# Attention over query blocks in the order 0, 4, 2, 5, 3, 1, output rows of blocks 4 and 5 first

## Chip, core and metric

One core of a Trainium2 chip runs the whole program. The metric is the device time in microseconds, as the median of the runs. TensorE does matrix products, VectorE, ScalarE and GpSimd work element by element, and SyncE only issues DMAs here.

## What is computed

Three stages, one behind the other: a decaying linear attention, a mixture of experts over 8 experts, and a second mixture over four attention experts. The change touches the third alone:

```
B, S, D, E, Hd = (2, 768, 512, 4, 64)
logits = x @ w_gate                       # the best two of four experts weigh in, w
for e in range(E):
    q, k, v = x @ wq[e], x @ wk[e], x @ wv[e]
    scores = scale * (q @ k.transpose(0, 2, 1))
    scores = np.where(causal, -1e9, scores)
    a = softmax(scores)
    ye = a @ v @ wo[e]
    out += mask[..., None] * w[:, :, kk:kk + 1] * ye
```

## The kernel before

**Tiling.** Each of the two batches makes one **pass** of the loop over `b`. Its 768 rows are C = 6 query blocks of 128; block qb looks at the key blocks 0 to qb, since the mask is causal. The four experts are two pairs (`pr`), in each pair `par` 0 and 1. That makes 24 units n: pair n // 12, block `QB_ORDER[n // 2 % 6]`, parity n % 2. Blocks 0 to 3 are called small here, 4 and 5 large. Two units of one block and pair are p = n // 2, from 0 to 11.

**A unit's way.** S(n), `scores(n)`, are the matmuls of queries and keys on TensorE (lines 1310 to 1314) into one of PSUM banks 0 to 3, a large unit into two of them; `score_after` says after which unit's exponential a bank is free. VectorE takes the row maximum (L1046), ScalarE the exponential and its sum (L686), VectorE two small steps to the reciprocal (L1052, L1054), and GpSimd scales the rows by it (L499). T(n), `turn_att(n)`, transposes the unit's qb + 1 blocks on TensorE (L1328) into bank 4 (a) or bank 5 (b): a small unit uses b where n is even and a where it is odd, a large one three blocks in a and the others in b. ScalarE copies bank 4 out (`copy_a`, L698), VectorE bank 5 (`copy_b`, L1064). The next turn into a bank waits for the copy of the one before. W(p), `weighted_values(p)`, multiplies both turned units with the values (L1343) and adds up in bank 6 for blocks 0 to 3 (half 0), in bank 7 for blocks 4 and 5 (half 1).

**Halves.** When the last block of a half is finished for a pair, ScalarE writes its rounded part (`av_high`, avh, L704) and VectorE the rest (`av_low`, avl, L1070). The first W of the next pair in this half waits for avl before it overwrites the bank. An output row block, `rows_out(t)` on TensorE (L1359 to L1361, six matmuls of 512 columns), needs avh and avl of both pairs. ScalarE copies it to one of three buffers (L710), SyncE stores it.

**Order.** All queues are written by hand and taken in order. TensorE's step n is: S(n); at steps 1 and 3 a projection of the second pair; T(n - 4); where n is even from 6 on, W(n / 2 - 3). ScalarE's step n is the exponential of n, `copy_a(n - 3)`, and `av_high` where it is due; VectorE's step is the maximum of n, at steps 3 and 5 a low part of the second pair's queries (`projected_low`, L1020, and W(0) waits for the last), the reciprocals of the pair before, `copy_b(n - 4)`, `av_low`. GpSimd goes through the units and, in the first pass, scales a block of rows of the next batch behind every other one (L505). In step 28 one row block of the output (EARLY = 1) lies ahead of the last W; the other five follow, in the first pass with the turns of the next batch's rows (L1250) between them. The line numbers are those of the kernel before; in the changed one the same statements stand one line lower, from `rows_out` on TensorE on two.

Of the kernel before, what the change touches and what calls it, by code (L numbers as in the profile page):

```python
# [13 lines left out]
P = 128  # L14
# [4 lines left out]
C = S // P  # L19
# [15 lines left out]
OUTS = 3  # L35
LAG = 4
# [65 lines left out]
def rows(ap, start, n):  # L102
    return ap[bass.ds(start, n), :]


def build_kernel(nc, qT, kT, kR, vR, wgate, w1, w2, w2nd, wo, decay, small, out):
# [3 lines left out]
    with ExitStack() as ctx:  # L110
# [70 lines left out]
        osb = sb("osb", [P, OUTS, D])  # L181
# [32 lines left out]
        bank = ctx.enter_context(nc.psum_tensor("bank", [P, 8, 512], F32))  # L214
# [48 lines left out]
        o_done, o_ready = sem("o_done"), sem("o_ready")  # L263
        stored = [sem(f"stored{s}") for s in range(OUTS)]
# [12 lines left out]


        UNITS = E2 * C
        QB_ORDER = (0, 1, 2, 3, 4, 5)  # L280
        EARLY = 1
        PROJECT_AT = (-1, -1, 1, 3)
        LOW_AT = (-1, -1, 3, 5)
        RECIP_AT = 2
# [1 line left out]
        def unit(n):  # L286
            return n // (2 * C), QB_ORDER[n // 2 % C], n % 2

# [56 lines left out]
        def half_done(half):  # L345

            return max(i for i, qb in enumerate(QB_ORDER) if qb // 4 == half) + 1

# [7 lines left out]
        def _(sp):  # L356
# [65 lines left out]
            with sp.Fori(0, B) as b:  # L422

                for pr in range(PR):
                    for keys, ready in ((kh, qkh_ready), (kl, qkl_ready)):
                        sp.wait_ge(ready, 16 * b + parts_written(4 * pr + 1))
                        for par in range(2):
                            sp.dma_start(keys[half_rows(1 - par), 2 * pr + par, :].bitcast(F32),
                                         keys[half_rows(par), 2 * pr + par, :].bitcast(F32)).then_inc(keys_in[pr], 16)
                for t in range(C):  # L430
                    sp.wait_ge(o_ready, C * b + t + 1)
                    sp.dma_start(rows(out, (C * b + t) * P, P), osb[:, t % OUTS, :]).then_inc(stored[t % OUTS], 16)
            for s in range(OUTS):
                sp.wait_ge(stored[s], 16 + 16 * NB // OUTS)

# [657 lines left out]
        def _(pe):  # L1093
# [119 lines left out]
            with pe.Fori(0, E) as e:  # L1213
                tb = pe.value_load(r_col(R_TB + e), min_val=0, max_val=MAX_TILES - 1)
                nt = pe.value_load(r_col(R_NT + e), min_val=1, max_val=MAXT)
                with pe.Fori(0, nt) as j:
# [3 lines left out]
                    for fb in range(FB):  # L1220
                        at = slice(fb * P, (fb + 1) * P)
                        to = bank[:, fb // 2, (fb % 2) * TW:(fb % 2) * TW + TILE]
# [9 lines left out]
                    for th in range(TH):  # L1232
                        at = slice(th * P, (th + 1) * P)
                        to = bank[:, 6 + th, :]
# [39 lines left out]
            with pe.Fori(0, B) as b:  # L1274
# [56 lines left out]
                def weighted_values(p):  # L1331
                    pr, qb, _ = unit(2 * p)
                    pe.wait_ge(attT_a_ready, TURNS * b + turns_a(2 * p + 1))
                    pe.wait_ge(attT_b_ready, TURNS * b + turns_b(2 * p + 1))
                    if p == 0:
                        pe.wait_ge(qkl_ready, 16 * b + 16)
                    if pr and p % C == half_begun(qb // 4):

                        pe.wait_ge(avl_ready, 2 * PR * b + 2 * (pr - 1) + half_order.index(qb // 4) + 1)
                    for kb in range(qb + 1):  # L1340
                        for par in range(2):
                            e = 2 * pr + par
                            last = pe.matmul(bank[par * HD:(par + 1) * HD, 6 + qb // 4, qb % 4 * P:(qb % 4 + 1) * P],  # L1343
                                             vg[:, kb, e * HD2:(e + 1) * HD2], attT[:, p % 3, par, kb, :],
                                             start=(kb == 0), stop=(kb == qb), skip_group_check=True)
                    last.then_inc(av_done, 1)

                def rows_out(t):
                    if t == 0:
                        pe.wait_ge(exp_done, UNITS * (b + 1))  # L1350
                        pe.wait_ge(avl_ready, 2 * PR * (b + 1) - 1)
                    if t == 4:
                        pe.wait_ge(avl_ready, 2 * PR * (b + 1))
                    if t >= 4:
                        pe.wait_ge(o_ready, C * b + t - 3)
                    to = bank[:, t % 4, :]
                    at = slice(t * P, (t + 1) * P)
                    for pr in range(PR):
                        pe.matmul(to, avh[:, pr, at], woh[:, pr, :], start=(pr == 0), stop=False)  # L1359
                        pe.matmul(to, avh[:, pr, at], wol[:, pr, :], start=False, stop=False)  # L1360
                        last = pe.matmul(to, avl[:, pr, at], woh[:, pr, :], start=False, stop=(pr == PR - 1))  # L1361
                    last.then_inc(o_done, 1)

                for n in range(UNITS + LAG + 1):
                    if n < UNITS:
                        scores(n)
                    for i in range(4):
                        if PROJECT_AT[i] == n:
                            project(4 + i)
                    m = n - LAG  # L1370
                    if 0 <= m < UNITS:
                        turn_att(m)
                    if n == UNITS + LAG:
                        for t in range(EARLY):
                            rows_out(t)
                    if m >= 2 and m % 2 == 0:
                        weighted_values(m // 2 - 1)

                with pe.If(b < B - 1):
                    for t in range(C + 2):  # L1380
# [39 lines left out]
```

## Time and profile before

| | us |
|---|---|
| median of 3 runs | 441.63 |
| lowest and highest | 440.08, 442.58 |
| the profiled execution's own time | 441.96 |
| its span in the profile | 440.4 |
| first pass, S(0) to W(11) | 307.2 to 353.2 |
| second pass, S(0) to W(11) | 384.0 to 430.0 |
| TensorE busy in the span | 400.6 (91%) |

The span runs from the first to the last instruction in the profile, and the run's own time has 1.6 us more around it. Between the passes lie the rest of the output rows, the turns of the next batch and its projections; behind the second the other five row blocks, their copy and the last store. A record of the profile gives an instruction's start and length; "idle before" is how long its engine had nothing to do ahead of it, with the engine that released it.

### The profile page before, as it was taken

What the parts mean: (1) busy time and instruction counts of PE and PEld (TensorE: products, weight loads), DVE (VectorE), ACT (ScalarE), POOL (GpSimd) and SP (SyncE); (2) the same over time, 40 slices, a digit from 0 to 9 for tenths busy, and PEclk for the clock granted to TensorE, in tenths of its full rate; (3) what the DMA queues carried; (4) which work ended last, traced back from release to release, by engine and by line L of the source; (5) the groups of instructions that cost most, each with busy time, mean ns of one, the idle gap of its engine ahead of it and who ended that gap; (6) DMA issues with size and microseconds to landing.
All of it is one profiled execution on the core that took longest, in us unless ns stands there. A gap on an engine that the chain in (4) does not pass through costs nothing.

```text
span 440.4 us, 9525 instructions
## 1 busy us (share of the span) xinstructions
PE 400.6 (91%) x3224; PEld 357.2 (81%) x3225; DVE 250.3 (57%) x483; ACT 230.3 (52%) x502; POOL 79.0 (18%) x100
## 2 busy tenths in 40 slices
PE   6999995397999999999999996599899899989987
PEld 5888783296999999999989895499787789978875
DVE  1576778775474746464646454335877441586740
ACT  4866665154464646464646462135666452466643
POOL 1011112011010101010000000730288300025330
PEclk9999998589999999999999999599999999999999
DMA  8958795777877776767767921542200030220003
GB/s 267 347 187 278 248 392 185 243 254 244 287 260 248 262 258 237 279 240 264 250 202 267 328 102 45 150 137 74 71 1 2 2 115 29 71 71 0 0 0 143
DMA packets 32354, 77.55 MB, mean 176 GB/s; under 512 B 3834, under 2 KB 4090, under 8 KB 32330
## 3 DMA queue, kind: packets, MB, share of 16 engines
q1 hardware_dynamic: 25642, 58.28, 39.2%
q0 software_dynamic: 4224, 14.68, 9.7%
q10 hardware_dynamic: 2464, 4.27, 2.7%
q8 instruction: 14, 0.23, 0.2%
q14 instruction: 10, 0.08, 0.1%
HBM read 56.18 MB, written 17.89 MB: 168 GB/s over the span
## 4 chain that ended last, share of the span: by engine, by line
PE 74%; issue 10%; DMA 7%; POOL 2%; DVE 2%; ACT 2%; SPq 1%; POOLq 1%; ACTq 0%; DVEq 0%
PE bank L1239 7%; PE bank L1240 7%; PE bank L1241 7%; PE bank L1226 6%; PE bank L1224 6%; PE bank L1225 6%; PE bank L1343 5%; PE bank L1328 5%; PE bank L1310 3%; PE bank L1314 3%; PE bank L1285 3%; PE bank L1284 3%; PE bank L1286 3%; POOL tokens_by_expert L448 2%; DMA tokens_by_expert<-zero 2%
## 5 line engine op out<-in xcount | busy, mean ns | idle before, releaser
L1224 PE MATMUL bank<-xh,w1h 128*128 128x240 f32 x256 | 71.1, 278 | 0.9 <-DVE xl L904 0.9
L1225 PE MATMUL bank<-xl,w1h 128*128 128x240 f32 x256 | 70.9, 277 | 0.0
L1226 PE MATMUL bank<-xh,w1l 128*128 128x240 f32 x256 | 70.8, 277 | 0.0
L898 DVE TENSOR_TENSOR w2l<-raw,w2h 128x1024 fp32r<-128x1024 f32 x32 | 37.2, 1221 | 42.7 <-ACT w2h L582 42.6
L582 ACT ACTIVATE w2h<-raw 128x1024 fp32r<-128x1024 f32 x32 | 31.7, 1051 | 47.8 <-PE bank L1241 45.7
L1239 PE MATMUL bank<-w2h,hh 128*128 128x512 f32 x128 | 50.6, 395 | 0.0
L1224 PEld LDWEIGHTS bank<-xh,w1h 128*128 128x128 f32 x256 | 49.4, 193 | 1.3 <-DVE xl L904 1.0
L499 POOL TENSOR_SCALAR att<-att,stat,mixw 128x128 f32<-128x128 f32 (+5 forms) x48 | 34.1, 719 | 88.9 <-DVE stat L1054 88.9
L1240 PE MATMUL bank<-w2l,hh 128*128 128x512 f32 x128 | 49.9, 390 | 0.0
L1241 PE MATMUL bank<-w2h,hl 128*128 128x512 f32 x128 | 49.8, 389 | 0.0
L1225 PEld LDWEIGHTS bank<-xl,w1h 128*128 128x128 f32 x256 | 49.4, 193 | 0.3
L1226 PEld LDWEIGHTS bank<-xh,w1l 128*128 128x128 f32 x256 | 49.4, 193 | 0.0
L898 DVE TENSOR_TENSOR w1l<-raw,w1h 128x1024 fp32r<-128x1024 f32 x32 | 37.0, 1219 | 0.6
L1046 DVE TENSOR_REDUCE stat<-bank 128x1 f32<-128x128 f32 (+5 forms) x48 | 29.5, 622 | 12.2 <-PE bank L1314 11.8
L686 ACT ACTIVATE att<-bank,stat 128x128 f32<-128x128 f32 (+5 forms) x48 | 30.4, 634 | 11.1 <-DVE stat L1046 10.8
L947 DVE SCALAR_TENSOR_TENSOR hl<-bank,hh 128x480 fp32r<-128x480 f32 x32 | 20.1, 655 | 27.5 <-ACT hh L623 27.5
L623 ACT ACTIVATE hh<-bank 128x480 fp32r<-128x480 f32 x32 | 17.4, 571 | 28.3 <-PE bank L1226 23.7
L1328 PE MATMUL bank<-cst,att 128*128 128x128 f32 x168 | 26.9, 277 | 4.9 <-ACT attT L698 3.3
L582 ACT ACTIVATE w1h<-raw 128x1024 fp32r<-128x1024 f32 x32 | 31.3, 1065 | 0.0
L456 POOL DMA_DIRECT2D xr<-tokens_by_expert x8 | 5.8, 728 | 127.9 <-PE bank L1203 115.0
L1241 PEld LDWEIGHTS bank<-w2h,hl 128*128 128x128 f32 x128 | 24.0, 188 | 5.1
L1239 PEld LDWEIGHTS bank<-w2h,hh 128*128 128x128 f32 x128 | 24.0, 188 | 4.8
(161 smaller groups left out, 863.3 us busy)
## 6 DMA issues: line engine op xcount, KB each, us to landing
raw<-in_w SPq DMA_DIRECT2D x64, 512.0 KB, 6.2
tokens_by_expert<-zero POOLq DMA_DIRECT2D x8, 512.0 KB, 6.5
xr<-tokens_by_expert POOLq DMA_DIRECT2D x8, 512.0 KB, 4.2
kt_in<-in_kT SPq DMA_DIRECT2D x12, 256.0 KB, 4.9
q_in<-in_qT SPq DMA_DIRECT2D x12, 256.0 KB, 3.5
out<-osb SPq DMA_DIRECT2D x12, 256.0 KB, 2.0
outputs_by_expert<-zero SPq DMA_DIRECT2D x6, 480.0 KB
v_in<-in_vR SPq DMA_DIRECT2D x11, 256.0 KB, 4.2
```

The source lines that it names most:

```text
L499: pool.tensor_scalar(att_rows(n), att_rows(n), stat[:, qb, 6 + par:7 + par], mixw[:, qb, e:e + 1], ALU.mult, ALU.mult).then_inc(att_ready, 1)
L582: act.activation(dst, raw[:, q, :], ACT.Copy).then_inc(w_hi, 1)
L686: act.activation(att_rows(n), scores_psum(n, (qb + 1) * P), ACT.Exp, bias=stat[:, qb, par:par + 1], accum_out=stat[:, qb, 2 + par:3 + par] ...
L898: dve.tensor_tensor(part(low), raw[:, q, :], part(high).bitcast(F32), ALU.subtract).then_inc(w_lo, 1)
L1046: dve.reduce_max(stat[:, qb, par:par + 1], psum, AX.X, negate=True).then_inc(rowmax_ready, 1)
L1224: pe.matmul(to, w1h[:, dc, at], xh[:, dc, 0:TILE], start=(dc == 0), stop=False)
L1225: pe.matmul(to, w1h[:, dc, at], xl[:, dc, 0:TILE], start=False, stop=False)
L1226: last = pe.matmul(to, w1l[:, dc, at], xh[:, dc, 0:TILE], start=False, stop=(dc == DC - 1))
L1239: pe.matmul(to, hh[:, fb, at], w2h[:, fb, :], start=(fb == 0), stop=False)
L1240: pe.matmul(to, hh[:, fb, at], w2l[:, fb, :], start=False, stop=False)
L1241: last = pe.matmul(to, hl[:, fb, at], w2h[:, fb, :], start=False, stop=(fb == FB - 1))
L1328: last = pe.transpose(bank[:, to, i * P:(i + 1) * P], att_rows(n)[:, kb * P:(kb + 1) * P], ident)
```

## The change

The blocks are taken in the order 0, 4, 2, 5, 3, 1 in both pairs of experts. The output row blocks are projected in the order 4, 5, 0, 1, 2, 3 (`ROWS_ORDER`), and two of them (EARLY = 2) lie within the unit steps: number 0 in step 27, ahead of T(23), number 1 in step 28, behind the last W. Number 0 waits for half 1 of both pairs, number 2 for half 0. All indices that count (banks, buffers, semaphores) go by the place k in the order; only the rows go by t. `half_order`, `score_after` and the places of `av_high` and `av_low` are worked out from the order: half 1 is now finished at the fourth block and half 0 at the sixth.

```diff
-        QB_ORDER = (0, 1, 2, 3, 4, 5)
-        EARLY = 1
+        QB_ORDER = (0, 4, 2, 5, 3, 1)
+        ROWS_ORDER = (4, 5, 0, 1, 2, 3)
+        EARLY = 2
...
-                def rows_out(t):
-                    if t == 0:
+                def rows_out(k):
+                    t = ROWS_ORDER[k]
+                    if k == 0:
                         pe.wait_ge(exp_done, UNITS * (b + 1))
                         pe.wait_ge(avl_ready, 2 * PR * (b + 1) - 1)
-                    if t == 4:
+                    if k == 2:
                         pe.wait_ge(avl_ready, 2 * PR * (b + 1))
-                    if t >= 4:
-                        pe.wait_ge(o_ready, C * b + t - 3)
-                    to = bank[:, t % 4, :]
+                    if k >= 4:
+                        pe.wait_ge(o_ready, C * b + k - 3)
+                    to = bank[:, k % 4, :]
...
                     m = n - LAG
+                    if n == UNITS + LAG - 1:
+                        rows_out(0)
                     if 0 <= m < UNITS:
                         turn_att(m)
-                    if n == UNITS + LAG:
-                        for t in range(EARLY):
-                            rows_out(t)
                     if m >= 2 and m % 2 == 0:
                         weighted_values(m // 2 - 1)
+                    if n == UNITS + LAG:
+                        rows_out(1)
```

SyncE stores the row blocks in the same new order.

**Where it shows, 1: from the first pair of experts to the second.** In these rows `attT` is a copy of a turned unit, `avh` the read-out of a half (128x512 is half 0), `att,stat` an exponential. ScalarE before, half 0 of the first pair in step 13:

```order
L698 ACTIVATE attT<-bank 128x384 [waits av_done]
L703 REGISTER_ALU
L704 ACTIVATE avh<-bank 128x512 [waits av_done]
L685 REGISTER_ALU
L686 ACTIVATE att,stat<-bank,stat 128x256 [waits rowmax_ready]
L695 REGISTER_ALU
L698 ACTIVATE attT<-bank 128x384 [waits av_done,turned_a]
```

ScalarE now, half 0 of the first pair in step 17, behind the copy of T(14):

```order
L687 ACTIVATE att,stat<-bank,stat 128x384 [waits rowmax_ready]
L696 REGISTER_ALU
L698 REGISTER_ALU [waits turned_a]
L699 ACTIVATE attT<-bank 128x384 [waits av_done]
L704 REGISTER_ALU
L705 ACTIVATE avh<-bank 128x512 [waits av_done]
L686 REGISTER_ALU
```

TensorE before, step 18: T(14), a turn of two blocks, and W(6), which waits for `avl_ready`:

```order
L1326 REGISTER_ALU [waits att_ready]
L1328 MATMUL bank<-cst,att 128x128 [waits attT_b_ready]
L1328 MATMUL bank<-cst,att 128x128
L1339 ISA [waits attT_b_ready,attT_a_ready]
L1343 MATMUL bank<-attT,vg 64x128 [waits avl_ready]
L1343 MATMUL bank<-attT,vg 64x128
L1302 REGISTER_ALU
L1310 MATMUL bank<-kh,qhl 128x512 [waits exp_done]
```

TensorE now, step 18: T(14), a turn of five blocks, and W(6):

```order
L1327 REGISTER_ALU [waits att_ready]
L1329 MATMUL bank<-cst,att 128x128 [waits attT_a_ready]
L1329 MATMUL bank<-cst,att 128x128 x2
L1329 MATMUL bank<-cst,att 128x128 [waits attT_b_ready]
L1329 MATMUL bank<-cst,att 128x128
L1340 ISA [waits attT_b_ready,attT_a_ready]
L1344 MATMUL bank<-attT,vg 64x128 [waits avl_ready]
L1344 MATMUL bank<-attT,vg 64x128
L1303 REGISTER_ALU
L1311 MATMUL bank<-kh,qhl 128x512 [waits exp_done]
```

The read-out of half 0 has moved from step 13, behind the copy of T(10), to step 17, behind the copy of T(14); W(6) stands right behind T(14) in TensorE's queue, now as before.

**Where it shows, 2: the end of a pass.** TensorE before, from the last turn T(23) to W(11):

```order
L1328 MATMUL bank<-cst,att 128x128 [waits attT_b_ready]
L1328 MATMUL bank<-cst,att 128x128 x2
L1350 ISA
L1351 ISA [waits exp_done]
L1359 MATMUL bank<-woh,avh 128x512 [waits avl_ready]
L1360 MATMUL bank<-wol,avh 128x512
L1361 MATMUL bank<-woh,avl 128x512
L1359 MATMUL bank<-woh,avh 128x512
L1360 MATMUL bank<-wol,avh 128x512
L1361 MATMUL bank<-woh,avl 128x512
L1343 MATMUL bank<-attT,vg 64x128 [waits attT_b_ready,attT_a_ready]
L1343 MATMUL bank<-attT,vg 64x128 x11
```

TensorE now, from T(23), a turn of two blocks, to W(11) and the second early row block (the first lies ahead of T(23)):

```order
L1320 REGISTER_ALU
L1329 MATMUL bank<-cst,att 128x128 [waits attT_a_ready,att_ready]
L1329 MATMUL bank<-cst,att 128x128
L1344 MATMUL bank<-attT,vg 64x128 [waits attT_b_ready,attT_a_ready]
L1344 MATMUL bank<-attT,vg 64x128 x3
L1361 MATMUL bank<-woh,avh 128x512
L1362 MATMUL bank<-wol,avh 128x512
```

W(11) has gone from behind a row block to right behind T(23), and has four matmuls in place of twelve.

## Rows read from the trace of the kernel before

**Rows 1.** Page, the span and the granted TensorE clock in 40 slices (tenths).

```profile
span 440.4 us, 9525 instructions
...
PEclk9999998589999999999999999599999999999999
```

**Rows 2.** Windows (us; busy and count of each engine; clock): both attention passes.

```profile
307.00:353.00 46.00, 42.85 (x373) 35.95 (x371) 31.14 (x74) 27.58 (x73) 26.25 (x30) 1.00 0.07 19
384.00:430.00 46.00, 42.85 (x373) 35.85 (x371) 30.37 (x74) 27.58 (x73) 17.02 (x24) 1.00 0.06 17
```

**Rows 3.** Waits in the second pass, TensorE: who for whom, total us, times, longest.

```profile
PE bank L1328 <- ACT attT L698: 1.6, 3, 0.9
PE bank L1343 <- DVE qhl L1020: 0.7, 1, 0.7
PE bank L1328 <- POOL att L499: 0.5, 1, 0.5
PE bank L1328 <- DVE attT L1064: 0.3, 1, 0.3
```

**Rows 4.** Timeline (start, us, engine): turns T(7) and T(8) of the second pass.

```profile
400.55 0.60 PE L1328 MATMUL bank<-cst,att 128*128 128x128 f32 x4
...
401.27 0.60 ACT L698 ACTIVATE attT<-bank 128x512 f32<-128x512 f32 x1 [0.78 <-PE bank L1328]
...
401.93 0.76 PE L1328 MATMUL bank<-cst,att 128*128 128x128 f32 x5 [0.43 <-ACT attT L698]
```

**Rows 5.** Timeline, TensorE: two neighbouring matmuls of an output row block, second pass.

```profile
430.93 0.40 PE L1360 MATMUL bank<-wol,avh 128*128 128x512 f32 x1
431.16 0.40 PE L1361 MATMUL bank<-woh,avl 128*128 128x512 f32 x1
```

**Rows 6.** Timeline: start of the second pass, last low part and first W.

```profile
391.94 1.14 DVE L1020 SCALAR_TENSOR_TENSOR qhl<-bank,qhl 64x384 fp32r<-64x384 f32 x2
...
392.01 0.43 PE L1328 MATMUL bank<-cst,att 128*128 128x128 f32 x2 [0.52 <-POOL att L499]
...
393.14 0.44 PE L1343 MATMUL bank<-attT,vg 128*64 128x128 f32 x4 [0.70 <-DVE qhl L1020]
```

**Rows 7.** Timeline: T(10), its ScalarE copy, then avh and avl.

```profile
405.17 0.87 PE L1328 MATMUL bank<-cst,att 128*128 128x128 f32 x6
...
405.83 0.49 ACT L698 ACTIVATE attT<-bank 128x384 f32<-128x384 f32 x1 [0.37 <-PE bank L1328]
...
406.22 0.59 ACT L704 ACTIVATE avh<-bank 128x512 fp32r<-128x512 f32 x1
...
406.85 0.69 DVE L1070 TENSOR_TENSOR avl<-bank,avh 128x512 fp32r<-128x512 f32 x1 [0.21 <-ACT avh L704]
```

**Rows 8.** Groups by form, second pass: count, busy us, mean ns, idle before.

```profile
L499 POOL TENSOR_SCALAR att<-att,stat,mixw 128x640 f32<-128x640 f32 x4 | 3.5, 880 | 3.4 <-DVE stat L1054 3.4
...
L1046 DVE TENSOR_REDUCE stat<-bank 128x1 f32<-128x640 f32 x4 | 3.3, 825 | 1.1 <-PE bank L1314 1.1
L686 ACT ACTIVATE att<-bank,stat 128x640 f32<-128x640 f32 x4 | 3.2, 796 | 0.6 <-DVE stat L1046 0.6
...
L1046 DVE TENSOR_REDUCE stat<-bank 128x1 f32<-128x256 f32 x4 | 1.7, 425 | 0.8 <-PE bank L1314 0.8
```

**Rows 9.** Timeline, TensorE: end of the second pass, T(19) to W(11).

```profile
419.91 0.60 PE L1328 MATMUL bank<-cst,att 128*128 128x128 f32 x4
421.37 0.74 PE L1328 MATMUL bank<-cst,att 128*128 128x128 f32 x5 [0.86 <-ACT attT L698]
...
428.44 1.53 PE L1343 MATMUL bank<-attT,vg 128*64 128x128 f32 x24
```

**Rows 10.** Timeline and windows: TensorE after its longest stop, and in the pass.

```profile
279.93 1.12 PE L1250 MATMUL bank<-cst,x 128*128 128x128 f32 x4 [8.00 <-DVE x L964]
...
284.00:286.00 2.00, 2.00 (x13) 2.00 (x13) 1.31 (x3) 0.60 (x1) 1.70 (x2) 0.68 0.63 170
...
390.00:393.50 3.50, 2.29 (x15) 1.50 (x14) 3.08 (x8) 2.29 (x7) 1.10 (x2) 1.00 0.00 0
```

More of the change, by code:

```diff
@@ L429, in _ @@
                                          keys[half_rows(par), 2 * pr + par, :].bitcast(F32)).then_inc(keys_in[pr], 16)
-                for t in range(C):
-                    sp.wait_ge(o_ready, C * b + t + 1)
-                    sp.dma_start(rows(out, (C * b + t) * P, P), osb[:, t % OUTS, :]).then_inc(stored[t % OUTS], 16)
+                for k, t in enumerate(ROWS_ORDER):
+                    sp.wait_ge(o_ready, C * b + k + 1)
+                    sp.dma_start(rows(out, (C * b + t) * P, P), osb[:, k % OUTS, :]).then_inc(stored[k % OUTS], 16)
             for s in range(OUTS):
```

## The prediction

> **What bounds the kernel now.** I read the page first for the span and the granted clock [rows 1], then the windows over the two attention passes. Each pass is 46 us long, TensorE is busy for 42.85 us of it, VectorE for 31 and 30, ScalarE for 27.6, GpSimd for 26 and 17 [rows 2]. So TensorE sets the pace, and 3.15 us of each pass are recorded as its idle time. The table of waits gives these back: 1.6 us in three waits for ScalarE's copies of turned blocks, 0.3 in one for VectorE's copy, 0.5 for GpSimd and 0.7 for a low part of the queries [rows 3]. The longest, 0.86 us, is T(20)'s for the copy of T(19)'s result [rows 9]. The reader should see that the matmuls are the same before and after, so that only these waits can change, and ones that do not exist yet.
>
> What a wait costs is a little more than its record. Two neighbouring matmuls of 512 columns start 0.23 us apart, but each has a record of 0.40 [rows 5], so a record hides 0.17 us of an idle engine. Six waits lose 3.15 + 6 x 0.17 = 4.2 us a pass. The Trainium skill (Perfetto Trace Analysis, "Tensor Engine Instruction (MATMUL, LD_WEIGHTS)") says that the end of a matmul is estimated by the profiler, not observed; the rows agree. Whoever takes the records at their face would set 3.2 us against the new waits below and add 1 us more a pass.
>
> **Part 1, the order 0, 4, 2, 5, 3, 1: hand-overs of the two turn banks.** A small block (0 to 3) uses bank 4 or bank 5, a large one (4, 5) both. A turn into a bank must wait until the turn before has been copied out. The price bare, with nothing in between: T(19) ends, T(20) starts 0.86 us of recorded idle later [rows 9], 1.0 us lost with the 0.17. The copy in it is of four blocks. With a short S in between less is left: T(7) to T(8) has 0.43 recorded, 0.6 lost; the copy runs 401.27 to 401.87 and T(8) starts at 401.93 [rows 4]. Ascending order has five such places a pass: T(8) 0.6, T(10) 0.2, T(12) 0.45, T(20) 1.0, T(22) 0.5, together 2.8 us (the first and fourth have rows; the other three are my shares of the remaining recorded waits [rows 3], each with its 0.17).
>
> In the new order every large pair has small neighbours on both sides, and each border collides: the odd large unit leaves bank 5 full for the small even one, the odd small unit leaves bank 4 full for the large one. I followed the queues, unit by unit. A hand-over takes about 0.25 to the copy's start, the copy 0.49 to 0.6, and 0.1 to the next turn: 0.9. Off this goes the S between, by its columns at 0.23 us for 512 [rows 5]: 0.3 for blocks 0 and 1, 0.4 for 2, 0.5 for 3, 0.75 for 4 and 5. T(4) and T(16) lose 0.6 each, because VectorE has the 768-column row maximum ahead of the copy; T(6), T(8) and T(18) lose 0.5 each, T(20) 0.95 with no S in between. That makes 3.7 us for 2.8, **+0.9 us a pass**; bounds -0.3 (the two row maxima out of the way, handoffs 0.15 shorter) and +1.7.
>
> **Part 2, the start of a pass.** Two large units now come second. VectorE's row maximum takes 0.825 us for them, for block 1 0.425 [rows 8], so two of them push the last low part of the queries, 1.14 us long and ending where W(0) starts [rows 6], later by 0.8 us, and ScalarE's longer exponentials (0.80 each [rows 8]) add about 0.3. But TensorE has more to do meanwhile: S(2), S(3) and S(6) are longer and T(2) has five blocks for two, some 1.7 us. Before, T(2) and W(0) lose 0.52 + 0.70 [rows 6] + 0.34 = 1.55; by my count 0.95 is left: **-0.6 us**, bounds -1.2 and +0.3.
>
> **Part 3, from the first pair of heads to the second.** W(6) begins accumulating in the bank of the half it belongs to, and must wait until that half's result of pair 0 has been read out by avh and avl. Ascending, half 0 is finished at W(3), three pairs before W(6). Now block 1 comes last, so half 0 is finished at W(5), and W(6), block 0, needs the same half at once. ScalarE's avh stands behind the copy of T(14) in its queue (the order shows it), VectorE's avl behind avh. Exactly this chain has rows: a turn starts at 405.17, its copy at 405.83, avh at 406.22, avl ends at 406.85 + 0.69 = 407.54 [rows 7], 2.4 us after the turn's start. T(14) itself has five blocks, as T(20) with its record of 0.74 [rows 9]. So W(6) shows 2.4 + 0.05 - 0.74 = 1.7 us of idle time and loses about 0.1 more: **+1.8 us**, bounds 1.4 and 2.0. S(19) and everything else on TensorE is queued behind it.
>
> A smaller one: T(14) is large and needs S(15)'s chain: row maximum 0.825, exponential 0.80, two small steps and the read of the sum about 0.6, GpSimd 0.88 [rows 8], with handoffs 3.3 us. TensorE has 2.9 us of work in between. **+0.4**, and 0.1 for W(5) behind a copy; bounds 0 and +1.
>
> **Part 4, the tail.** The turns of blocks 3 and 1 are short, and W(10) and W(11) now stand one turn or none behind the turn that they need. T(21) to W(10): hand-over 0.9 less T(22)'s 0.22, 0.7. T(23) to W(11): 0.25 + 0.38 + 0.1, again 0.7, because the first output row block, which covered this copy before, is now issued ahead of T(23). **+1.4 us**, bounds 1.0 and 1.6. The second early row block lies behind W(11): 1.4 us (six times 0.23 [rows 5]) and a change of matmul form of 0.2, against avh and avl of half 0, 0.59 + 0.69 [rows 7] and handoffs of 0.3. They just cover each other, so rows 0 to 3 start at no cost; if the cover is gone, 0.2 us. Blocks 4 and 5 first on the output costs nothing: same count, same three buffers, stores in the order in which they are made. GpSimd's scalings of the next batch (first pass) fit into its idle time, 26.25 us of 46 [rows 2].
>
> **Sum.** A pass: +0.9 - 0.6 + 1.8 + 0.5 + 1.4 = +4.0 us, where W(11)'s end was 428.44 + 1.53 = 429.97 [rows 9]. Both passes lie on the path, nothing between or behind them shrinks: +8.0. The profiled span would go from 440.4 [rows 1] to 448.4, that execution's own 441.96 to 450.0, the median of 441.63 to **449.6**. The lows of all terms at once give +0.9 a pass, the highs +6.6: 443.4 and 454.8; hardly all together.
>
> **Rivals.** (a) The same, smaller: W(6) finds its bank free earlier than I think, or the start gives its bound. For it: the start is where my hand count is weakest. Against: rows 7 are the very chain. W(6) at 0.7 and the start at -1.2: +2.3 a pass, 446.2. (b) The same, larger: VectorE falls behind from the start (768-column maxima among copies) and each later copy is late; the pass keeps 67% of it busy now, 31.14 of 46 [rows 2]. +5.5 a pass, 452.6. (c) **Faster:** small pairs between large ones shelter the copies, as the alternation suggests; all 2.8 us of hand-overs go, the start gives -0.6, and W(6), T(14) and the tail come at their low bounds, 1.4, 0 and 1.0: -1.0 a pass, 439.6. It decides from the point where an S and its neighbours last over 0.9 us between any two turns in one bank; S of blocks 1 and 0 is 0.3, which speaks against it. (d) No change: the hand-overs go entirely, the rest as forecast: -2.8 - 0.6 + 1.8 + 0.5 + 1.4 = +0.3 a pass, 442.2. (e) The clock: after 8.0 us idle TensorE turns four blocks in 1.12 us [rows 10] where 0.60 is usual [rows 9], the level of 1.2 GHz, and 5 us later the window still shows 0.68. Idle 1.2 of 3.5 us left it at 1.00 [rows 10]. If the 1.8 us at W(6) took it down, 2.6 us more a pass: 454.8. The Trainium skill (TensorE: Matmul & The Clock Gate, "What's actually happening") has idle as what takes the clock to that lower level; the trace agrees for 8 us and shows nothing between that and 0.9. That the change does not do what it says is ruled out by the order of the instructions.
>
> **Chances.** Forecast 0.55, (a) 0.20, (b) 0.12, (c) 0.04, (d) 0.06, (e) 0.03. A measurement of this kernel can tell about 0.5%, 2.2 us: faster 0.04, same 0.06, slower 0.90. The range, 445.0 to 453.6, holds the forecast, most of (a) and (b), and leaves out the sums of all bounds at once.
>
> **What would show it.** Right: in each pass one wait of W for VectorE's avl of 1.4 to 1.8 us recorded; waits of T for copies in five or six places, up to 0.8 each; two waits of W for ScalarE's copy near the end, 0.5 each; passes of 50 us, TensorE still busy for 43; the clock at 1.0. Wrong: no wait for avl (the queue on ScalarE is not what holds it), T(6), T(8), T(18) without idle time (hand-overs sheltered), W(0) waiting over 1.5 us (VectorE late at the start), or a window below 1.00 behind W(6).

## The result, and the profile after

The changed kernel took 448.81 us, the median of 4 runs (444.79 to 450.33), beside 441.0 us (440.08 to 442.58) for the kernel before on the same chip: a ratio of 1.0159 with a 95% interval of 1.0083 to 1.0235. Measured once more later, among the experiments, it took 449.65 us (446.94 to 452.05, 6 runs) for 440.78, a ratio of 1.0214 (1.0177 to 1.0251). The forecast was 449.6. The ratios, here and below, leave out single executions in a second, slower state, which medians and ranges still contain (one of experiment 2, two of experiment 9, one of the kernel before beside experiments 1 to 4).

The page of the kernel after, its first lines and the granted clock in 40 slices, which answer to [rows 1]:

```profile
span 448.1 us, 9517 instructions
...
PEclk9999997599999999999999997899998999999899
```

The span has grown by 7.7 us. The clock had two dips before, near slices 8 and 26 of the 40, and has them still; now there are two more single 8s behind the second, one at about 340 us and one at about 420 us. Those are places where something new happens.

Windows over the two attention passes and over three short stretches behind 337.6 us (window, its length, busy time and count of TensorE, its weight loads, VectorE, ScalarE and GpSimd, granted clock, DMA share, GB/s), as [rows 2]:

```profile
305.60:356.30 50.70, 45.48 (x373) 37.53 (x372) 30.74 (x74) 27.18 (x74) 26.13 (x30) 0.97 0.06 17
387.00:437.60 50.60, 45.38 (x373) 37.39 (x372) 30.24 (x74) 27.26 (x74) 16.91 (x24) 0.97 0.06 16
337.60:339.00 1.40, 1.40 (x9) 1.13 (x9) 0.00 (x0) 0.11 (x2) 1.40 (x2) 0.83 0.05 12
339.00:342.00 3.00, 3.00 (x13) 2.49 (x12) 1.82 (x3) 1.37 (x3) 1.28 (x2) 0.51 0.00 0
342.00:344.00 2.00, 2.00 (x25) 1.66 (x25) 0.96 (x4) 0.78 (x2) 1.38 (x2) 1.00 0.01 4
```

The same 373 matmul records make TensorE busy for 45.4 us where it was 42.85, and the clock of the pass is 0.97 where it was 1.00. The three short windows show where: behind 337.6 us the clock is at 0.83, then 0.51, then 1.00 again.

Measured from the first matmul of S(0) to the end of W(11), a pass took 45.97 and 45.95 us before, and takes 50.53 and 50.50 now: +4.55 us each, +9.1 together. The span shows 7.7 of them, since the first pass began at 305.7 us here and at 307.2 before, behind stages in which nothing is changed. Between the two passes lie 30.8 us before and after, and from the second one to the last output matmul 7.2 and 7.3. So the whole change is inside the passes, as the prediction had it. That start of the first pass moved between 302.7 and 309.1 us over all profiles of this study, while a pass of one kernel, with the clock the same, repeats within 0.1 us (in one kernel, below, 0.45). **A pass is the better ruler**, and what follows is read from passes, with the timed ratios beside them.

The table of TensorE's waits in both passes (who waits for whom, total us, times, longest), as [rows 3], which is of one pass:

```profile
PE bank L1344 <- DVE avl L1071: 3.3, 2, 1.7
PE bank L1344 <- ACT attT L699: 2.2, 4, 0.6
PE bank L1329 <- DVE attT L1065: 1.9, 4, 0.7
PE bank L1329 <- POOL att L500: 1.8, 4, 0.6
PE bank L1329 <- ACT attT L699: 1.1, 4, 0.3
```

The first row is W(6), once a pass; the second is W(10) and W(11); the others are turns. The low part of the queries, which had 0.7 us a pass in [rows 3], is no longer among them. The timeline of TensorE in the second pass has each of them (start in us, duration, and in brackets the idle time before it and who ended it):

```profile
396.36 0.76 PE L1329 MATMUL bank<-cst,att 128*128 128x128 f32 x5 [0.61 <-POOL att L500]
...
403.54 0.88 PE L1329 MATMUL bank<-cst,att 128*128 128x128 f32 x6 [0.22 <-ACT attT L699]
...
407.08 0.66 PE L1329 MATMUL bank<-cst,att 128*128 128x128 f32 x4 [0.30 <-DVE attT L1065]
...
416.54 0.76 PE L1329 MATMUL bank<-cst,att 128*128 128x128 f32 x5 [0.28 <-POOL att L500]
...
418.95 0.44 PE L1344 MATMUL bank<-attT,vg 128*64 128x128 f32 x4 [1.65 <-DVE avl L1071]
...
426.46 0.84 PE L1329 MATMUL bank<-cst,att 128*128 128x128 f32 x6 [0.32 <-ACT attT L699]
...
429.96 0.66 PE L1329 MATMUL bank<-cst,att 128*128 128x128 f32 x4 [0.65 <-DVE attT L1065]
...
433.43 1.09 PE L1344 MATMUL bank<-attT,vg 128*64 128x128 f32 x16 [0.55 <-ACT attT L699]
...
436.89 0.66 PE L1344 MATMUL bank<-attT,vg 128*64 128x128 f32 x8 [0.55 <-ACT attT L699]
```

In order these are T(2), T(6), T(8), T(14), W(6), T(18), T(20), W(10) and W(11). Together they are 5.1 us of recorded idle time. What a record hides behind it is not 0.17 us everywhere: the last matmul of a turn has a record of 0.27 us, and a W that need not wait starts 0.20 us behind it, so a wait of W hides only 0.07; in front of a turn it is 0.16. With that the nine lose 6.3 us. Three places too short for the table add 0.5: T(3) and T(4) lose 0.2 each, W(0) 0.1. The first pass has the same nine, each within 0.02 us.

Now the chain that holds W(6), from the timeline of all engines in the first pass, which answers to [rows 7]:

```profile
335.19 0.76 PE L1329 MATMUL bank<-cst,att 128*128 128x128 f32 x5 [0.27 <-POOL att L500]
...
335.85 0.49 ACT L699 ACTIVATE attT<-bank 128x384 f32<-128x384 f32 x1 [0.28 <-PE bank L1329]
...
336.24 0.59 ACT L705 ACTIVATE avh<-bank 128x512 fp32r<-128x512 f32 x1
...
336.86 0.69 DVE L1071 TENSOR_TENSOR avl<-bank,avh 128x512 fp32r<-128x512 f32 x1 [0.34 <-ACT avh L705]
...
337.60 0.44 PE L1344 MATMUL bank<-attT,vg 128*64 128x128 f32 x4 [1.65 <-DVE avl L1071]
```

T(14) begins at 335.19; its copy, avh, avl and W(6) follow 0.66, 1.05, 1.67 and 2.41 us later. Before, the same steps stood 0.66, 1.05 and 1.68 behind T(10) [rows 7], and nobody waited for them. What TensorE does next, still the first pass, is slower than the same instructions elsewhere:

```profile
339.19 1.27 PE L1329 MATMUL bank<-cst,att 128*128 128x128 f32 x5
340.11 0.78 PE L1311 MATMUL bank<-kh,qhl 128*128 128x512 f32 x1
```

A turn of five blocks has a record of 1.27 us, 0.76 at T(14), and a matmul of 512 columns 0.78, where [rows 5] has 0.40. That is the lower clock level, 1.2 GHz.

So the result raises three questions: how much of the 4.55 us a pass belongs to the wait of W(6) and how much to the clock behind it, what the tail costs, and whether the new order of the blocks does any good apart from that.

### The profile page after: what moved, and what is told of

Its sections match the earlier page's. It is cut to its first block, busy times and chain, and to the rows that moved or that the text cites. A ratio compares the mean times of both kernels' runs of the same rounds, so it can differ in the third digit from the quotient of the medians.

```text
span 448.1 us, 9517 instructions
## 1 busy us (share of the span) xinstructions
PE 406.6 (91%) x3224; PEld 361.1 (81%) x3225; DVE 250.6 (56%) x483; ACT 230.1 (51%) x502; POOL 78.6 (18%) x100
## 4 chain that ended last, share of the span: by engine, by line
PE 75%; issue 10%; DMA 6%; POOL 3%; DVE 3%; ACT 2%; POOLq 1%; SPq 0%; ACTq 0%; DVEq 0%
PE bank L1240 7%; PE bank L1242 7%; PE bank L1241 6%; PE bank L1227 6%; PE bank L1225 6%; PE bank L1226 6%; PE bank L1344 5%; PE bank L1329 5%; PE bank L1311 3%; PE bank L1286 3%; PE bank L1285 2%; PE bank L1287 2%; PE bank L1315 2%; POOL tokens_by_expert L449 2%; DMA tokens_by_expert<-zero 2%
## 5 line engine op out<-in xcount | busy, mean ns | idle before, releaser
L1329 PE MATMUL bank<-cst,att 128*128 128x128 f32 x168 | 28.5, 290 | 4.8 <-DVE attT L1065 1.9
L699 ACT ACTIVATE attT<-bank 128x384 f32<-128x384 f32 (+3 forms) x32 | 14.8, 462 | 33.8 <-PE bank L1329 33.5
L1344 PE MATMUL bank<-attT,vg 128*64 128x128 f32 x336 | 24.1, 283 | 5.6 <-DVE avl L1071 3.3
```

Source lines behind the costliest of these rows:

```text
L1329: last = pe.transpose(bank[:, to, i * P:(i + 1) * P], att_rows(n)[:, kb * P:(kb + 1) * P], ident)
```

## The experiments

Below, "pass" is always from S(0) to the end of W(11), first and second pass of the profiled execution, to be set against 45.97 / 45.95 before and 50.53 / 50.50 after. Ratios are against the kernel before, timed beside it.

**1. Read half 0 out one step earlier.** The kernel after, with avh and avl of half 0 of the first pair of experts issued one step earlier on ScalarE and VectorE, ahead of the copies of T(14) in their queues:

```diff
-if n == min(2 * C * pr + 2 * half_done(half) + LAG + 1, UNITS + LAG):
+if n == min(2 * C * pr + 2 * half_done(half) + LAG + 1, UNITS + LAG) - (pr == 0 and half == 0):
     av_high(pr, half)        # the same on VectorE, with + LAG + 2, for av_low
```

> The changed kernel with one edit: avh and avl of half 0 of the first pair of experts come one step earlier in the queues of ScalarE and VectorE (steps 16 and 17, ahead of the copy of T(14)). Theory (the read-out stood behind the copy of T(14), and the 1.65 us of idle TensorE ahead of W(6) took its clock down for 3.5 us): both W(6) waits go, the clock stays at 1.00 in both passes, a wait of T(16) for VectorE's copy of 0.4 to 0.6 us shows where the slow clock had hidden it; each pass shortens from 50.5 us by 1.8 + 1.1 - 0.5 = 2.4 us to about 48.1. Time about 444. Rival (W(6) would next wait for something else, such as the copies of T(13) or VectorE's queue): the wait moves, passes stay within 1 us of 50.5. Rival (the clock falls for another reason): passes 49.2, the clock still below 1.00 at the start of the second pair.

Measured: 443.26 us (441.08 to 444.99, 10 runs), ratio 1.0081 (1.0047 to 1.0114). Passes 47.76 / 47.66, so 2.8 us shorter each. TensorE's waits in both passes, and the window around the place of W(6) in the first:

```profile
PE bank L1344 <- ACT attT L699: 2.2, 4, 0.6
PE bank L1329 <- DVE attT L1065: 2.2, 5, 0.7
PE bank L1329 <- POOL att L500: 1.9, 5, 0.6
PE bank L1329 <- ACT attT L699: 1.1, 4, 0.3
...
337.00:342.00 5.00, 4.68 (x48) 3.88 (x44) 2.74 (x7) 2.60 (x9) 3.77 (x5) 1.00 0.01 3
```

The wait for avl is gone and the clock stays at 1.00. A pass of 48.1 us was expected. In place of that wait T(16) waits 0.17 us for GpSimd in one pass and 0.26 for VectorE in the other, which the slower matmuls had covered before. So the queue position of the read-out makes 2.8 of the 4.55 us; wait and clock are not told apart yet.

**2. Keep the wait, keep TensorE busy.** The kernel after, with seven more matmuls of 512 columns between T(14) and W(6), into a bank that the next S overwrites; their results are never read:

```diff
+if m == 14:
+    pe.wait_ge(exp_done, UNITS * b + 18)
+    for _ in range(7):
+        pe.matmul(bank[:, score_bank[19], :], qhl[:, 0, 0:P], kh[:, 0, 0:512], start=True, stop=True)
 if m >= 2 and m % 2 == 0:
     weighted_values(m // 2 - 1)
```

> The changed kernel with seven matmuls of 512 columns more between T(14) and W(6), into a score bank that S(19) overwrites next; their result is never read. They take 7 x 0.23 = 1.6 us, as long as the wait. Theory (idle time at W(6) takes the clock down): W(6) starts when it did, 2.4 us behind T(14), but the clock stays at 1.00 behind it; S(19) to W(7) take 3.0 to 3.2 us in place of 4.1 and 3.6; passes 50.5 - 1.1 + 0.5 (T(16)'s wait comes out) = about 49.9. Rival (the clock fell for another reason than idle time, such as load): it falls again, passes 50.5 or more.

Measured: 447.72 us (442.61 to 451.45, 4 runs), ratio 1.0133 (1.0014 to 1.0253). Passes 49.40 / 49.42. The timeline of TensorE there, and two windows:

```profile
335.16 0.76 PE L1329 MATMUL bank<-cst,att 128*128 128x128 f32 x5 [0.28 <-POOL att L500]
335.68 1.85 PE L1380 MATMUL bank<-kh,qhl 128*128 128x512 f32 x7
337.58 0.44 PE L1344 MATMUL bank<-attT,vg 128*64 128x128 f32 x4
...
337.60:339.00 1.40, 1.40 (x11) 1.14 (x12) 0.00 (x0) 0.08 (x1) 1.40 (x2) 1.00 0.00 0
339.00:342.00 3.00, 2.74 (x32) 2.17 (x30) 2.69 (x6) 2.20 (x5) 1.72 (x3) 1.00 0.00 0
```

W(6) starts 2.42 us behind T(14), as in the changed kernel (2.41), so the fill has not delayed it; the clock stays at 1.00 where it was 0.83 and 0.51; and the pass is 1.1 us shorter. **The clock behind the wait costs 1.1 us a pass, the wait itself 49.4 - 47.7 = 1.7.** It would be more than 1.1 if T(16) had not got its own wait back in the filled kernel (0.26 us recorded). More work on TensorE made the pass shorter. That the clock held in these two passes could be chance, since it sometimes holds behind an unfilled wait too (3 of 10 times, see the end); but experiments 3 and 10 each have one pass of either kind, and give the same 1.1 us.

**3. A row block behind the last turn.** The kernel after, with the first early row block of the output between T(23) and W(11), where it stood before the change, instead of ahead of T(23):

```diff
-if n == UNITS + LAG - 1:
-    rows_out(0)
 if 0 <= m < UNITS:
     turn_att(m)
+if n == UNITS + LAG:
+    rows_out(0)
```

> The changed kernel with the first early output row block between T(23) and W(11), as in the kernel before, in place of ahead of T(23). Theory (T(23) to W(11) is an uncovered copy): the second wait of W for ScalarE's copy goes, 0.55 us of record and 0.7 lost; passes 49.8 us, time about 1.4 below the changed kernel's. Rival (T(23) then waits for GpSimd, since it comes 1.4 us earlier): the pass stays at 50.5, with a wait of T(23) in place of W(11)'s.

Measured: 445.4 us (443.86 to 447.21, 4 runs), ratio 1.013 (1.0054 to 1.0207). Passes 48.74 / 49.86. The end of its first pass, and windows behind W(6) in the first and in the second pass:

```profile
351.11 0.44 PE L1329 MATMUL bank<-cst,att 128*128 128x128 f32 x2
351.30 0.48 PE L1361 MATMUL bank<-woh,avh 128*128 128x512 f32 x1
...
352.87 0.66 PE L1344 MATMUL bank<-attT,vg 128*64 128x128 f32 x8
...
338.00:341.00 3.00, 2.74 (x30) 2.22 (x31) 2.63 (x6) 2.20 (x5) 1.71 (x3) 1.00 0.00 0
...
418.00:421.00 3.00, 3.00 (x18) 2.46 (x18) 2.14 (x4) 1.41 (x4) 0.00 (x0) 0.57 0.00 0
```

W(11) stands behind the six matmuls of the row block and waits for nothing. The two passes differ by 1.12 us, and the windows say why: W(6) waits 1.65 us in both, but the clock fell in the second pass only. Each pass has to be set against the pass with the same clock: 49.86 against 50.50, 0.64 shorter, and 48.74 against the 49.40 of experiment 2, 0.66. The uncovered copy at the end costs 0.65 us.

**4. The wait without the order.** The kernel before, ascending, with the read-out of half 0 put off by four steps, so that W(6) has to wait for it as in the changed kernel:

```diff
-if n == min(2 * C * pr + 2 * half_done(half) + LAG + 1, UNITS + LAG):
+if n == min(2 * C * pr + 2 * half_done(half) + LAG + 1, UNITS + LAG) + 4 * (pr == 0 and half == 0):
     av_high(pr, half)        # the same on VectorE for av_low
```

> The kernel before, order ascending, with one edit: avh and avl of half 0 of the first pair of experts come four steps later (steps 17 and 18), so that W(6) finds its bank unread as in the changed kernel. Theory (the wait comes from where the read-out stands, not from the order of the blocks as such): W(6) waits for avl about 1.6 us, the clock falls behind it for some 3.5 us; passes 46.0 + 1.8 + 1.1 = 48.9, time about 5.8 us above the kernel before. Rival (in ascending order GpSimd and the copies get ahead in that wait and it is made good later): passes 47 or less. Rival (the clock falls only after the whole pattern of waits of the new order): passes 47.8, clock 1.00.

Measured: 445.49 us (440.96 to 445.99, 4 runs), ratio 1.0108 (1.0016 to 1.02). Passes 49.39 / 47.81. Its longest waits, the start of W(6) in the first pass, and windows behind W(6) in the first and in the second pass:

```profile
PE bank L1343 <- DVE avl L1070: 3.6, 2, 1.8
...
335.65 0.44 PE L1343 MATMUL bank<-attT,vg 128*64 128x128 f32 x4 [1.79 <-DVE avl L1070]
336.02 0.79 PE L1310 MATMUL bank<-kh,qhl 128*128 128x512 f32 x1
...
335.65:338.00 2.35, 2.35 (x10) 1.90 (x11) 0.79 (x2) 0.04 (x2) 1.95 (x2) 0.58 0.00 0
...
418.00:421.00 3.00, 3.00 (x25) 2.49 (x24) 2.45 (x5) 2.05 (x6) 1.52 (x2) 1.00 0.00 0
```

The same instructions in the old order with this one wait cost 1.86 us where the clock holds (47.81 for 45.95) and 3.42 where it falls (49.39 for 45.97). So the wait of W(6), with its two possible prices, is a matter of the queues and not of the block order as such.

**5. Output rows in ascending order.** The kernel after, with rows 0 to 5 in order and no row block early, the other part of the change undone (the two calls within the unit steps are gone, and the first row block waits for the last avl):

```diff
-ROWS_ORDER = (4, 5, 0, 1, 2, 3)
-EARLY = 2
+ROWS_ORDER = (0, 1, 2, 3, 4, 5)
+EARLY = 0
```

> The changed kernel with the new order of the blocks alone: output rows in the order 0 to 5, none of them within the unit steps (EARLY = 0), so the first of them waits for both halves of both pairs. Theory (rows of blocks 4 and 5 first is cover for the read-out of half 0, 0.59 + 0.69 and handoffs, 1.6 us): behind W(11) of the second pass TensorE waits about 1.4 us recorded for avl; from S(0) to the last output matmul of the second pass 57.8 + 1.6 = 59.4 us, and more if the clock falls behind that wait. T(23) to W(11) keeps its 0.55 us. Rival (the row part is worth nothing, the read-out is hidden anyway): 57.8.

Measured: 455.27 us (2 runs) for 439.55, ratio 1.0341 (1.0287 to 1.0395). The passes end earlier, 49.07 / 49.07, since no row block lies in them any more (1.4 us); with it they would be the 50.5 of the changed kernel. What comes behind is read from TensorE's timeline at the end of the second pass, and a window there:

```profile
438.04 0.66 PE L1344 MATMUL bank<-attT,vg 128*64 128x128 f32 x8 [0.55 <-ACT attT L699]
440.12 0.70 PE L1359 MATMUL bank<-woh,avh 128*128 128x512 f32 x1 [1.42 <-DVE avl L1071]
440.62 0.63 PE L1360 MATMUL bank<-wol,avh 128*128 128x512 f32 x1
...
440.10:444.00 3.90, 3.88 (x10) 3.07 (x11) 0.00 (x0) 0.60 (x1) 0.00 (x0) 0.56 0.00 0
```

The first row block waits 1.42 us for the last avl, and then its matmuls start 0.43 us apart (440.62, the next at 441.05) where [rows 5] has 0.23: this stop took the clock down too. From S(0) to the last output matmul of the second pass it is 60.67 us, in the changed kernel 57.78. Rows of blocks 4 and 5 first, two of them early, are therefore worth 2.9 us at the end of the kernel, the clock included; the order of the rows and their early place are not told apart. (At the first pass, whose end has other work in it, the wait is 0.40, and from S(0) of one pass to S(0) of the next it is 81.9 us for 81.4.) That part of the change is what keeps the new order from costing more.

**6. Both mends.** The kernel after with the edits of experiments 1 and 3.

> The changed kernel with both mends: half 0 of the first pair read out one step earlier, and the first early row block between T(23) and W(11). Theory (the two losses are independent, 2.8 and 0.65 us a pass): passes 50.5 - 2.8 - 0.65 = 47.05 us, clock 1.00 in both, 1.1 us a pass above the kernel before; time about 442 to 442.5. Rival (they overlap): 47.5 or more.

Measured: 444.79 us (442.62 to 445.94, 4 runs), ratio 1.0112 (1.0068 to 1.0155). Passes 47.10 / 47.04, the clock at 1.00: the two savings add up as expected. The timed ratio is higher than two passes of +1.1 us explain (+2.2, a ratio of 1.005); its profiled execution had a span of 441.1 us for 440.4 before. I have no reason for the rest and go by the passes; experiment 8 shows the same (1.013 for +2.7 us, 1.006).

**7. The new order in the first pair of experts only.** The kernel before, with an order per pair, and the read-out of experiment 1:

```diff
-QB_ORDER = (0, 1, 2, 3, 4, 5)
+QB_ORDER = ((0, 4, 2, 5, 3, 1), (0, 1, 2, 3, 4, 5))
```

(The lookups take the pair as well, and half_done and its like get it as an argument.)

> The kernel before with the order 0, 4, 2, 5, 3, 1 in the first pair of experts only, ascending in the second, output rows as before, and half 0 of the first pair read out at steps 16 and 17 so that W(6) does not wait. Theory (large blocks early give TensorE work while the last low part of the queries is made: start 0.8 us better; hand-overs of the turn banks in the first pair 1.6 us for 1.25): passes 46.0 - 0.8 + 0.35 = 45.5 us, 0.4 below the kernel before; time 0.9 us below it, less than the runs can tell. Rival (the alternation costs in either pair): passes 46.5 or more. Rival (it helps by more than the start): 45.0 or less.

Measured: 442.18 us (439.29 to 445.07, 10 runs), ratio 1.0054 (1.0015 to 1.0092). Passes 46.81 / 46.81, +0.85. The expectation missed, and the table of waits shows by what:

```profile
PE bank L1344 <- DVE avl L1071: 1.5, 2, 0.8
```

W(6) still waits 0.77 us for avl, 0.85 lost. The likely reason, not tested by itself: the second pair begins with blocks 0 and 1 here, whose scores and turns are short, so TensorE reaches W(6) sooner than with blocks 0 and 4, and one step earlier is not early enough. Take the 0.85 off and the pass is 45.96, as before the change: **in the first pair the new order gains nothing and costs nothing**, what the start gives going to the turns. A stop of 0.77 us left the clock alone.

**8. The new order in the second pair only.** The kernel after with the first pair ascending, early rows as changed.

> The changed kernel with the ascending order in the first pair of experts, 0, 4, 2, 5, 3, 1 in the second only, output rows as in the changed kernel. Half 0 of the first pair is read out at step 13 there, so W(6) does not wait. Theory (what is left of the loss without W(6) and the clock, 1.7 us a pass, lies wholly in the second pair's hand-overs and tail, and the first pair gains 0.4): passes 47.7 + 0.4 = 48.1 us, T(16), T(18), T(20), W(10) and W(11) waiting as in the changed kernel; the start's waits for GpSimd and for the low part are back at 0.52 and 0.70. Rival (the first pair's hand-overs are the loss): 46.8 or less.

Measured: 446.01 us (2 runs), ratio 1.013 (1.0075 to 1.0186). Passes 47.30 / 47.29, +1.34, where 48.1 was expected, +2.1: a miss. No wait for avl; T(2), W(0) and T(8) wait as before; T(12) 0.35, T(16) 0.26, T(18) 0.32, T(20) 0.65, W(10) and W(11) 0.55 each. Of the 1.34 us, 0.65 are the copy of experiment 3, and 0.7 are left for the new order itself in the second pair.

**9. A gentler order.** Blocks 0, 4, 1, 2, 3, 5 in the first pair, so that block 4 fills the slow start, and ascending in the second, everything else as before, with the lookups of experiment 7:

```diff
-QB_ORDER = (0, 1, 2, 3, 4, 5)
+QB_ORDER = ((0, 4, 1, 2, 3, 5), (0, 1, 2, 3, 4, 5))
```

> The kernel before with the order 0, 4, 1, 2, 3, 5 in the first pair of experts, ascending in the second, output rows as before. One large block stands second, where it gives TensorE work while the last low part is made; half 0 is finished at the fifth block, its read-out comes at steps 15 and 16, ahead of W(6). Theory (the start is what the new order is good for, each further large block among small ones only adds hand-overs): T(2) waits about 0.6 us for GpSimd, W(0) not at all; T(4) loses 0.3, T(10) and T(12) 0.7 together for 1.25 before; passes 46.0 - 0.8 - 0.25 = about 44.9 to 45.3 us, a gain of 0.7 to 1.1 a pass, 1.4 to 2.2 us of time. Rival (TensorE then waits elsewhere in the first pair): 45.8 or more.

Measured: 441.06 us (437.06 to 443.98, 12 runs) for 440.78, ratio 0.9992 (0.9965 to 1.0019). Passes 46.22 / 45.77 where 44.9 to 45.3 was expected: a miss, and no gain. TensorE's first three waits in the second pass:

```profile
391.33 0.77 PE L1329 MATMUL bank<-cst,att 128*128 128x128 f32 x5 [0.93 <-POOL att L499]
...
403.43 0.88 PE L1329 MATMUL bank<-cst,att 128*128 128x128 f32 x6 [0.41 <-ACT attT L698]
...
407.28 0.30 PE L1329 MATMUL bank<-cst,att 128*128 128x128 f32 x1 [0.28 <-DVE attT L1065]
```

W(0)'s wait is gone, but T(2) waits 0.93 for GpSimd in its place (0.52 before), and the borders around block 4, T(10) with 0.41 and T(12) with 0.28, take the rest. The extra work moved the wait at the start; it did not remove it.

**10. The changed kernel again**, unedited.

> The changed kernel, unedited, once more beside the kernel before. Theory (the clock falls behind W(6)'s wait in most of the passes but not in all; the other waits are the same in each execution): W(6) waits 1.65 us in both passes again, every other wait repeats within 0.05 us; a pass is 50.5 us long where the clock falls and 49.4 where it does not. Time 7 to 9 us above the kernel before.

Measured: 449.65 us, as said at the top; passes 50.50 / 49.39. Windows around W(6), first and second pass:

```profile
336.00:345.00 9.00, 7.32 (x50) 6.03 (x51) 4.75 (x10) 4.49 (x11) 5.97 (x7) 0.81 0.01 3
417.00:425.00 8.00, 5.84 (x50) 4.55 (x49) 4.82 (x12) 4.53 (x11) 3.25 (x4) 1.00 0.00 0
```

W(6) waits 1.65 us in both, the clock falls in one of them, and the passes differ by 1.1 us. So the price of 1.1 us for the clock, found with an edit in experiment 2, appears here within one execution of one kernel. In the second pass, where the clock holds, T(16) waits 0.27 us for VectorE's copy; in the first it doesn't.

## Why the prediction came out as it did

The direction, the size and the main mechanism were right: 449.6 was said, 448.81 and 449.65 were measured, and the largest term is the wait of W(6) for avl. That the total came so close is luck in part: one term was missing and another was too large by about as much. By its steps:

- **Only waits can change** [rows 2, 3]: nearly. Of the 4.55 us of a pass, 2.6 are new waiting (6.3 and 0.5, for 4.2 before), and most of the rest is slower matmuls. TensorE busy for 45.4 us, where 43 was named, is the sign that this sentence had a hole; where the clock holds, in the second pass of experiment 10, it is busy for 43.9.
- **The wait of W(6), +1.8:** right. 1.65 recorded and 1.72 lost, 1.7 by experiments 1 and 2; in experiment 4 it is 1.79 recorded and 1.86 by the pass, 0.07 again. The 0.17 of [rows 5] was not the one to add. The chain copied from [rows 7] came out within 0.03 us at each step.
- **T(14), +0.4 and 0.1 for W(5):** 0.28 recorded, 0.45 lost at T(14), none at W(5). Right.
- **The tail, +1.4:** W(10) and W(11) lose 0.62 each, 1.25 together. Right; and experiment 3 shows that 0.65 of it come from the place of one row block.
- **Hand-overs, 3.7 for 2.8:** too large. T(8) 0.47, T(18) 0.49 and T(20) 0.82 are close to the 0.5, 0.5 and 0.95 that were said. T(6) loses 0.4 (0.5 said), T(4) 0.2 and T(16) 0.4 where the clock holds (0.6 each said): the row maximum of 768 columns that was to stand in the way of VectorE's copy has mostly run by the time the turn ends. The sum is 2.8, so the term is about 0 and not +0.9.
- **The start, -0.6:** somewhat too large a gain. T(2) loses 0.77, W(0) 0.1 and T(3) 0.2, for 1.45 before (0.68 and 0.77): -0.4. The low part of the queries still ends in time because TensorE has more to do meanwhile.
- **The clock at 1.0:** wrong, by one of the prediction's own signs ("a window below 1.00 behind W(6)"), and this is rival (e), given 0.03. It was priced at 2.6 us a pass from a stop of 8 us; a stop of 1.65 costs 1.1. The errors cancel: the hand-overs come 0.9 lower than said, the start 0.2 higher, W(6), T(14) and the tail together 0.3 lower, and the clock adds 1.1, so that the measured terms add up to +4.1. That is luck. The step that failed is the one that took "idle 1.2 of 3.5 us left it at 1.00" [rows 10] as speaking for a stop of 1.7, when that idle time was in two pieces of 0.5 and 0.7. Nor is it so that the trace had nothing between 0.9 and 8.0 us: its earlier stages have stops of 1.26, 1.58 and 2.56 us. The clock fell during the one of 1.58 (0.58 in the window from 73.40 to 75.00 us) and held through the one of 2.56 (last section). They were not read; they point both ways, and the chance of 0.03 was too low. The Trainium skill (TensorE: Matmul & The Clock Gate, "What's actually happening") has idle as what takes the clock down; the traces agree for 8 of the 11 stops of 1.42 to 1.79 us in and behind the passes, while most stops of 1.5 to 3.5 us at about 100 us left it up (last section).
- **The sum, +4.0 a pass and +8.0 for both:** 4.55 and 9.1 were measured. The 0.4 between the terms as measured and the pass lies in no wait that I found and stays open. Experiments 6 and 7 show some of it, +1.1 and +0.85 where their waits give +0.75 and +0.65. Experiment 8, ascending in the first pair, shows none, +1.34 for +1.3, so it belongs to the new order in the first pair. The time of the whole kernel came out nearer to the forecast than the passes did, because the stages ahead of them took 1.5 us less in the profiled execution; that too is luck.
- **Rows 4 and 5 first cost nothing:** right as far as it goes, but costed against the old order. Within the new order they are worth 2.9 us at the end (experiment 5), because in ascending order of rows the first output block would wait for the last avl.

Per pass, then, as the runs have it: the wait of W(6) 1.7, the clock 1.1 where it falls, the copy in the tail 0.65, T(14) at the border 0.45; that leaves some 0.65 for W(10) and the turns of the second pair (experiment 8: 0.7), and about nothing for the first pair (experiment 7). The same per pass from the other side: both mends together leave +1.1 (experiment 6). None of the kernels measured here beats the one before. That this holds for every mixed order was not tried; where GpSimd and the low part of the queries limit the start (experiment 9), a large block early only changes the name of what is waited for.

## What to carry to other kernels

When work is put in another order, look first at what the order was hiding: here a result had three pairs of blocks in which to be read out and then none, and the wait followed from queue positions alone, so it could be priced to 0.1 us before it existed, from the same chain elsewhere in the trace. A copy that sits behind another in an engine's queue can be moved by one step for free (experiment 1: 2.8 us a pass). And an idle stretch on TensorE can cost more than its length: price a new wait of the length of those here, 1.4 us and more, with and without the clock, and if it can't be removed, try to fill it.

## What the runs showed of the hardware

**Stops of 1.4 to 1.8 us took TensorE's clock down here, often but not always.** W(6)'s wait of 1.65 to 1.79 us was followed by the lower level in 7 of 10 passes: both of the changed kernel's first profile, one of two in experiments 3, 4 and 10, both in experiment 5; and so was the wait of 1.42 us at the end of experiment 5. It never was where the wait was filled (experiment 2), absent (1, 6, 8 and 9) or 0.77 us long (7); with the kernel before these are 14 passes, none with a stop of over 0.94 us, all at 1.00. The clock fell 0.9 us behind the end of the stop in the changed kernel's first pass (0.83 in the 1.4 us behind it, then 0.51), 0.4 us behind it in experiment 4 (0.58) and 1.6 in experiment 5, and was back at 1.00 by 342 us in the first profile. It cost 1.1 us in the new order and 1.6 in the old, where nothing behind it had slack to give.

**The length of a stop alone does not decide.** At about 100 us, in a stage that the change does not touch, TensorE waits for a DMA. In the kernel before this is a stop of 2.56 us, and the window behind it shows the clock at 1.00:

```profile
102.36 1.10 PE L1203 MATMUL bank<-cst,xr 128*128 128x128 f32 x8 [2.56 <-DMA xr<-tokens_by_expert]
...
102.36:106.00 3.64, 3.64 (x20) 3.19 (x21) 2.17 (x3) 2.94 (x5) 0.00 (x0) 1.00 0.66 268
```

This stop lasts 1.5 to 3.5 us in 11 of the 12 profiles, and the clock fell at it in two, those of experiments 5 (3.5 us) and 8 (2.7 us). In the 8 us before it TensorE had no recorded wait; ahead of W(6) in the changed kernel there is T(14)'s of 0.27. Whether that makes the difference was not tested, and what decides between the two outcomes at W(6) stays open.

**A fall of the clock is not what sets the spread of a kernel's times here.** The passes of one execution differ by 1.1 us (experiment 10), so two such places could put up to 2.2 us between a kernel's best and its worst (an estimate from these passes). The changed kernel's runs spread over 5.1 and 5.5 us, but so do those of kernels without such a stop: 4.9 us for the 13 runs of the kernel before beside experiments 5 to 8, 5.8 for the 10 of experiment 7. Most of the spread lies in stages that the change does not touch, as the start of the first pass shows.
